# Attention stage of a three-stage kernel: the scores of tiles 0 and 1, and of tiles 2 and 3, issued one behind the other

**Profiler page.** How to read it: one execution, slowest core, us unless ns; L and a number is a source line. 1 busy time by engine, 2 the same in 40 slices (tenths; PEclk the granted TensorE clock), 3 DMA queues, 4 the chain that set the end, 5 groups by cost and what they waited for, 6 DMA issues and landing times. The chain is left out here.

```text
span 637.1 us, 11954 instructions
## 1 busy us (share of the span) xinstructions
PE 577.6 (91%) x4633; PEld 504.8 (79%) x4633; DVE 425.3 (67%) x759; ACT 356.2 (56%) x818; POOL 104.0 (16%) x141
## 2 busy tenths in 40 slices
PE   1879898998799999999999869898999899989887
PEld 0667676777799999999999868787788788878665
DVE  6689888998456765756767733847574766565653
ACT  1547475976555665665677514655555455444551
POOL 1312211310000000000000000433142323323330
PEclk9979797999999999999999979899999999999989
DMA  8529689942700040040030030200102000000002
GB/s 347 165 61 199 153 217 264 238 154 49 200 2 1 1 149 1 1 148 0 0 113 37 1 119 31 74 2 0 40 30 83 23 28 26 2 25 26 26 1 75
DMA packets 22264, 49.56 MB, mean 78 GB/s; under 512 B 6924, under 2 KB 14500, under 8 KB 21348
## 3 DMA queue, kind: packets, MB, share of 16 engines
q1 hardware_dynamic: 22212, 48.85, 26.1%
HBM read 34.69 MB, written 14.16 MB: 77 GB/s over the span
## 5 line engine op out<-in xcount | busy, mean ns | idle before, releaser
L1139 POOL TENSOR_SCALAR att_a<-att_a,att_rden,att_gate 128x128 f32<-128x128 f32 (+5 forms) x96 | 73.1, 771 | 388.5 <-DVE att_rden L1308 388.5
L1186 ACT ACTIVATE att_a<-att_ps,att_nmax 128x128 f32<-128x128 f32 (+5 forms) x96 | 60.0, 630 | 79.7 <-DVE att_nmax L1301 62.6
L73 PE MATMUL hid_ps<-hid_g_lo,hidw_w_hi 128*128 128x384 f32 x192 | 66.6, 347 | 8.0 <-DVE hid_g_lo L911 7.9
L901 DVE SCALAR_TENSOR_TENSOR hid_cv<-hid_h,hidw_conv_sb,hid_cv 128x768 f32<-128x768 f32 x64 | 65.0, 1015 | 4.7 <-ACT hid_cv L841 3.6
L73 PE MATMUL hid_ps<-hidw_x_lo,hidw_w_hi 128*128 128x384 f32 x192 | 64.7, 337 | 2.9 <-DVEq L248 1.9
L74 PE MATMUL hid_ps<-hid_g_hi,hidw_w_lo 128*128 128x384 f32 x192 | 66.0, 344 | 0.0
L75 PE MATMUL hid_ps<-hid_g_hi,hidw_w_hi 128*128 128x384 f32 x192 | 65.9, 343 | 0.0
L74 PE MATMUL hid_ps<-hidw_x_hi,hidw_w_lo 128*128 128x384 f32 x192 | 64.3, 335 | 0.0
L75 PE MATMUL hid_ps<-hidw_x_hi,hidw_w_hi 128*128 128x384 f32 x192 | 64.2, 335 | 0.0
L1301 DVE TENSOR_REDUCE att_nmax<-att_ps 128x1 f32<-128x128 f32 (+5 forms) x96 | 55.2, 616 | 12.4 <-PE att_ps L1412 11.5
L455 ACT ACTIVATE rec_a_t<-rec_ident,rec_bon 128x128 f32<-128x128 f32 x192 | 58.6, 389 | 0.7
(11 more groups left out here) (163 smaller groups left out, 1338.0 us busy)
## 6 DMA issues: line engine op xcount, KB each, us to landing
rec_kr<-in_kr_img SPq DMA_DIRECT2D x10, 576.0 KB, 9.9
rec_kr<-in_kr_img SPq DMA_DIRECT2D x3, 1536.0 KB, 10.0
rec_v_n<-in_v_img SPq DMA_DIRECT2D x8, 576.0 KB, 10.7
x_features<-rec_x_p SPq DMA_DIRECT2D x16, 288.0 KB, 10.2
hidw_x_t<-x_features SPq DMA_DIRECT2D x12, 384.0 KB, 5.2
z_features<-hid_z_t SPq DMA_DIRECT2D x4, 1152.0 KB, 5.2
raw<-z_features SPq DMA_DIRECT2D x12, 384.0 KB, 4.2
out_y<-att_o_sb SPq DMA_DIRECT2D x24, 192.0 KB, 1.9
```

Of the source, the lines that this page charges most:

```text
L73: nc.tensor.matmul(dst, xh, yl, start=start, stop=False, skip_group_check=True)
L901: V.scalar_tensor_tensor(out=cv[:, f % 2, :], in0=h[:, f % 2, 2 * side:2 * side + S], scalar=conv_sb[:, 2 * NF * side + f % NF:2 * NF * si ...
L1139: G.tensor_scalar(probs, probs, rden[:, t % STEPS, e:e + 1], gate[:, b % 2, 2 * ep + e, i:i + 1], ALU.mult, ALU.mult).then_inc(a_scaled, 1)
L1186: A.activation(a[:, t % NA, e, 0:n], ps[:, start:start + n], ACT.Exp, bias=nmax[:, t % STEPS, e:e + 1], accum_out=den[:, t % STEPS, e:e + ...
```

**Timings so far.**

- time, median of 3: 634.89 us (634.37 to 640.72)
- profiled execution: its time, its span: 638.79 us, 637.1 us
- TensorE matmuls busy: 577.6 us (91% of the span)
- VectorE, ScalarE busy: 425.3 us (67%), 356.2 us (56%)
- GpSimd busy: 104.0 us (16%)
- L1139, GpSimd scales the weights: 73.1 us, 96 instructions
- L1186, exponentials on ScalarE: 60.0 us busy, idle before them 79.7 us
- L1301, row maxima on VectorE: 55.2 us busy, idle before them 12.4 us

**Reference program.**

```python
logits = x @ w_gate                      # top 2 of 4 experts get a weight w, the others none
for e in range(E):
    q = x @ wq[e]
    k = x @ wk[e]
    v = x @ wv[e]
    scores = scale * (q @ k.transpose(0, 2, 1))
    scores = np.where(causal, -1000000000.0, scores)
    scores = scores - scores.max(-1, keepdims=True)
    a = np.exp(scores)
    a /= a.sum(-1, keepdims=True) + 1e-09
    ye = a @ v @ wo[e]
    for kk in range(K):
        mask = topk[:, :, kk] == e
        out += mask[..., None] * w[:, :, kk:kk + 1] * ye
```

**Patch.** At the start of a step with tile 0 TensorE's list now has the scores of tile 0 and then those of tile 1; at the start of a step with tile 2, those of tiles 2 and 3. The steps of tiles 1 and 3 begin without scores. Tiles 4 and 5 stay as they were, and so do the waits inside `scores` and the lists of all other engines. (`C` is 6.)

```diff
             for t in range(NT + LAG_V):
                 weigh, first, second = rows[t + 1]
-                if t < NT:
+                if t < NT and t % C in (0, 2):
+                    scores(t)
+                    scores(t + 1)
+                elif t < NT and t % C > 3:
                     scores(t)
                 for g in weigh:
                     group(g)
```

**Effect.** Slower: a run takes 0.73% more time than it did.

The changed kernel takes 641.24 us (median of 16 runs, 637.98 to 651.28), the kernel before beside it 636.18 us (median of 16). The ratio is 1.0073, 95% interval 1.005 to 1.0095: slower by 0.7%, 4.6 us. The ratio leaves out slow runs, such as the one of 651.28 us, in which the mean granted clock of TensorE was 0.918 against about 0.97 in the others. The forecast was 633.4 us, with a range up to 638.5.

A forecast was written before the change was run, and what follows sets the result against it. The prediction took the kernel to be bound by TensorE's list where the change acts. Waits won, 2 to 3 us, less about 1 us given back in the last batch: 634.9 - 1.5 = 633.4 us, range 629.5 to 638.5.

The forecast's parts named there:

- TensorE is full in the middle, so a new order of its list is worth nothing there: Middle stretches: matmuls are busy for 28.43 of 29.00 us, so permuting TensorE's list should be worth nothing.
- Tile 4's wait shrinks, as tile 3's maxima can start as soon as VectorE is through: Scores of tile 4: their wait for exponentials shrinks, since tile 3's maxima and exponentials can start earlier; no separate size given.
- The gain of 2 to 3 us: Scores waiting for exponentials, 8.2 us in 7 places: a quarter to a third, 2 to 3 us, is won.
- About 3 us of slack for tile 3's scores behind tile 1's exponentials: Middle batch: tile 1's exponentials end at 483.04 us, tile 2's scores at about 486.45, so no new wait arises.
- 1 us back in the last batch, at tile 3: Thin last batch: about 1 us is lost again, where tile 3's scores may wait for tile 1's exponentials.
- the way to the other side: Steps without scores: later value product, transposes and projections leave PSUM banks full; waits like the 2.5 us triple, 640 us.

**Why the prediction was wrong.**

The kernel became 0.7% slower (ratio 1.0073, interval 1.005 to 1.0095), where I had forecast 1.5 us of gain. The attention consists of eight stretches, one for each pair of experts of each of the four batches. Most of the loss arose in two of them, the first pairs of the two middle batches ("middle stretches" below), which grew from 29.9 to 31.4 us each.

The main cause: there TensorE lost the 1.1 us of work (tile 3's scores) that had covered the way to tile 4's scores, while that way stayed as long. It leads through VectorE and ScalarE: copy of the last output product, subtraction that splits the next batch's input z into high and low parts, maxima of tile 3, exponentials of tile 3, 3.57 us in both kernels. TensorE's work beside it fell from 4.03 to 3.03 us. What had been 0.46 us to spare became a wait of 0.60 us, and tile 5, which had not waited there, waits 0.35 us in turn. Tile 4 comes 0.71 us and tile 5 another 0.40 us later: 1.1 of the 1.5 us that each of those stretches lost.

Runs show it from three sides. With VectorE's maxima of tiles 1 and 3 moved right behind those of tiles 0 and 2 in the changed kernel, and nothing else, the stretch fell from 31.4 to 30.2 us, and the kernel took 634.05 us, ratio 0.9984 (0.9954 to 1.0014). With only the z split moved behind the maxima it fell to 30.1 us, and the same move in the kernel before, which had the time to spare, was worth 0.1 us there. With one more 0.95 us subtraction on this chain the kernel before, its TensorE list untouched, lost 0.9 us in each of these stretches. Its ratio of 1.0071 holds more than that: 2.3 us were lost in the very first stretch, which had 6.8 instead of 3.4 us with TensorE's clock at half (last section).

Point by point:

- "TensorE is full in the middle, so a new order of its list is worth nothing there." This step failed. It was busy for 28.43 of 29.00 us because nothing happened to be late, and the spare time was 0.46 us at tile 4 and 0.15 us at tile 5. I took a full engine for one that cannot lose. Two thirds of the loss, 3.0 of the 4.4 us that the attention grew by, arose in the middle stretches.
- "Tile 4's wait shrinks, as tile 3's maxima can start as soon as VectorE is through." This step failed too, with the wrong sign. Tile 4 waited 2.75 us in 2 stretches before and 4.78 us in 4 now. VectorE came to tile 3's maxima 1.1 us later, counted from tile 2's scores, since its fixed list has a copy before the maxima that waits for TensorE's last product of the step, and that product now stands behind tile 3's scores. Tile 3's maxima had never waited for tile 3's scores in these batches. I read the time when the scores were ready and not the place of their reader in VectorE's list. The gain of 2 to 3 us was also mis-sized: of the 8.2 us of waits for exponentials, tile 4 had 2.75 us, all in the first and the last stretch, and tile 5 of the second pairs 3.9 us.
- "About 3 us of slack for tile 3's scores behind tile 1's exponentials." Right in the middle batches and in the last one: no wait arose at tile 3. In the first stretch its wait for tile 1's exponentials grew from 0.54 to 1.27 us, but its scores start 7.04 us after tile 0's in both kernels, and the stretch kept its 23.16 us.
- "1 us back in the last batch, at tile 3." The size was near, the place wrong. The last stretch lost 1.3 us, 0.86 us of it at tile 4, whose wait went from 1.82 to 2.62 us. There the value product is on the chain: with tile 3's scores put behind it, tile 4 started 14.30 us after tile 0 as before (14.34), against 15.20 us with the change. In the middle stretches the same edit changed nothing (31.4 us). Tile 5 came 0.7 us later still, and 0.3 us were given back behind it. Both kernels have 3.4 us at half clock there, from 15.58 us after tile 0 on; they now cover most of tile 4's scores, which they did not before.
- "The value product and what follows it come 1 to 2 us later to VectorE, TensorE then runs into full PSUM banks, and the projections' waits triple", the way to the other side. The first half happened, by 1.1 us. But what it held up was the maxima behind it in VectorE's list. The projections' waits for the low part of k stayed at 2.5 us, and the transposes' waits for ScalarE's copies grew only from 0.7 to 1.3 us. The price named, up to 640 us, was close to the outcome by luck.
- A gain exists: tile 5 in the second pairs of experts waits about 1.0 instead of 1.3 us. With only the scores of tiles 2 and 3 put together those stretches were 0.3 us shorter. Putting those of tiles 0 and 1 together costs the same 0.3 us there, so the change as a whole shows almost none of it.

What putting the scores of tiles 0 and 1 together costs, 0.36 us in the middle stretches, lies between the transposes of tiles 4 and 5 and tile 2's scores. A wait of 0.20 us for ScalarE's copy is seen there. Moving that copy ahead of another took the wait away, but made the next one later, and tile 2 came at 10.42 instead of 10.28 us after tile 0. So this part is seen in the trace and not shown by a run that undoes it; the other 0.16 us stay open.

The idea was sound once the other engines' lists followed. With tiles 2 and 3 alone made together, their maxima and exponentials in pairs too, and the z split behind the maxima, the kernel takes 629.27 us (median of 6), ratio 0.9867 (0.9805 to 0.9928).

**What to carry to other kernels.**

Where every engine runs a fixed list, an early result is worth something only if its reader comes up early in its own list; move the reader along or leave the producer. Before work is pulled forward on a full engine, measure the spare time of each wait that the old place covered: start of the wait's target minus end of what it waits for. If that is less than the work that leaves, expect about the difference back as a wait: here 1.1 us left a place with 0.46 us to spare, and 0.60 us came back. And compare repeated stretches of one trace: they agreed within 0.1 us here, where whole runs of a kernel spread over 10 us.

**What the runs showed of the hardware.**

TensorE's granted clock fell to half after short idle times early in the attention, and the first of its eight stretches is the most uneven one, 20.6 to 25.9 us over all kernels here. In the kernel with the scores of tiles 0 and 1 alone made together TensorE stood idle 2.5 us before tile 4. Windows of that kernel (length, busy time by engine, granted clock, DMA):

```profile
391.00:398.00 7.00, 3.39 (x21) 2.52 (x21) 5.70 (x12) 4.87 (x14) 3.72 (x4) 0.98 0.00 0
398.00:401.00 3.00, 2.83 (x18) 2.15 (x20) 2.52 (x5) 0.40 (x2) 2.21 (x2) 0.50 0.00 0
401.00:404.00 3.00, 3.00 (x17) 2.48 (x14) 1.67 (x4) 2.42 (x6) 0.00 (x0) 0.50 0.92 322
```

And of the kernel before, whose 398 us is about the place in the program where the first of those windows begins:

```profile
398.00:401.00 3.00, 1.48 (x10) 0.92 (x11) 2.57 (x6) 1.75 (x5) 1.79 (x2) 0.98 0.00 0
401.00:404.00 3.00, 3.00 (x12) 3.00 (x11) 2.13 (x6) 2.12 (x7) 1.56 (x2) 0.50 0.00 0
```

The clock was 0.50, which is 1.2 GHz instead of 2.4 GHz, for 6.8 us in the first and 3.4 us in the second, and the first stretch took 25.85 against 23.16 us. The place of this time counts as well as its length. Tile 4's scores start 13.98 and 13.97 us after tile 0's in the two. In the kernel before, the half clock lies ahead of them, and TensorE still had to wait 0.93 us for tile 3's exponentials when it came there. In the other it starts 0.4 us ahead of them and lies almost all behind, on the busy side, and from tile 4's scores to tile 5's it takes 7.24 instead of 4.56 us.

Five kernels have no time at half clock in the first stretch, and it took 20.6 to 22.4 us in them. All five also have a changed list on VectorE, so this difference is not the clock's alone: with the maxima of the changed kernel moved along, the first stretch took 22.07 us although it held 3.4 us at half clock. With the z split moved behind the maxima in the kernel before, two splits of 0.95 us left VectorE's way to tile 4, and no time at half clock fell into the stretch. Tile 4 came 1.75 us earlier and the stretch became 1.9 us shorter, while the waits for exponentials in it grew from 1.5 to 2.0 us. The trace lets one estimate what the clock had to do with it. In the kernel before, TensorE was ready for tile 4 at 13.04 us (13.97 less its wait of 0.93 us). With the late split its longest wait for GpSimd ahead of tile 4 was 0.69 us shorter, 0.34 instead of 1.03 us. With the same half clock it would have been ready at about 12.35 us, against the 12.22 us measured. So nearly all of the 1.75 us are the two splits on VectorE, and the clock's share is an estimated 0.1 us, which no run here separates.

GpSimd's scaling of the weights is slower beside a z split of VectorE: the two scalings of tile 2 took 2.08 us with a split beside them, and 1.31 us with the split moved away.

The Trainium skill, page "TensorE: Matmul & The Clock Gate", section "Part 1: The HAM clock gate (the "warmup" mystery)", says that the gate has two settings only, half and full rate. The traces of all kernels here agree: every stretch of the clock's record reads 0.5 or 1.0, and figures such as 0.98 are means over a window.
